# Identity matmuls in two pauses of the first batch's attention

### What is the reference?

```python
# q, k, v: (4, 8, 576, 64)
q_s = softmax(q, axis=-1)
k_s = softmax(k, axis=2)                      # over the 576 positions
kv = np.einsum('bhsd,bhse->bhde', k_s, v)
x = np.einsum('bhsd,bhde->bhse', q_s, kv)     # then (2304, 512)

gate = 1.0 / (1.0 + np.exp(-(x @ w_gate)))    # w_gate, w_val: (512, 1536)
x = (gate * (x @ w_val)) @ w_out              # w_out: (1536, 512)

e = argmax(x @ route, axis=1)                 # 8 experts, capacity 576
out[i] = prob[i, e] * (np.maximum(x[i] @ w1[e], 0) @ w2[e])
```

### What was edited?

`keep_busy` issues float32 matmuls of the 128 by 128 identity by itself into the first 128 columns of `gate_ps`. `take` waits until VectorE has read the last "B" out of that bank. Six of them stand ahead of the last pair's "C", eight ahead of the first "X". Nothing reads what they write, and the first tile's gate starts its sum anew in the same bank.

```diff
+        BUSY_AHEAD_OF = {("C", 3): 6, ("X", 0): 8}
...
+            def keep_busy(times):
+
+                take(gate_ps, k_shifted, PAIRS)
+                for _ in range(times):
+                    pe.matmul(gate_ps[:, 0:P], ident[:, :], ident[:, :], start=True, stop=True)
+
             pe.wait_ge(consts_set, POOL_CONSTS)
             pe.wait_ge(dve_consts, DVE_CONSTS)
             for kind, p in FIRST_ATTENTION:
+                if (kind, p) in BUSY_AHEAD_OF:
+                    keep_busy(BUSY_AHEAD_OF[kind, p])
                 if kind == "X":
                     x_of(0, p)
                 else:
```

### Where does the old version spend its time?

The page is one execution under the profiler, slowest core; times in us unless marked ns, Lnnn a source line. Parts: engine busy times, 40 slices in busy tenths (PEclk is TensorE's granted clock), DMA queues, the critical chain, the costliest instruction groups (busy, mean ns, idle before and its releaser), DMA issues.

```text
span 768.7 us, 11439 instructions
## 1 busy us (share of the span) xinstructions
PE 727.6 (95%) x4292; PEld 656.8 (85%) x4292; DVE 382.1 (50%) x849; ACT 292.8 (38%) x507; POOL 270.2 (35%) x240
## 2 busy tenths in 40 slices
PE   1889999999989999999999999999997999999996
PEld 1689999999889988898899989998986998998984
DVE  8745433543377645676444437723862342442532
ACT  2656643113344433543521132432543333433432
POOL 4567641221343332343322232153463442241202
PEclk9999999999999999999999999999999999999998
DMA  9982299900112111121010002222105543351331
GB/s 206 277 277 52 50 121 138 242 6 1 42 40 54 47 35 53 47 47 32 5 38 1 1 1 96 99 52 78 42 1 142 201 107 107 130 169 62 110 123 48
DMA packets 87989, 64.94 MB, mean 84 GB/s; under 512 B 47364, under 2 KB 77576, under 8 KB 87816
## 3 DMA queue, kind: packets, MB, share of 16 engines
q1 hardware_dynamic: 83592, 54.85, 30.2%
q0 software_dynamic: 4352, 9.49, 4.0%
HBM read 49.32 MB, written 15.00 MB: 84 GB/s over the span
## 4 chain that ended last, share of the span: by engine, by line
PE 87%; DVE 5%; DMA 2%; issue 2%; ACT 2%; POOL 1%; SPq 0%; POOLq 0%; DVEq 0%; ACTq 0%
PE val_ps L1083 9%; PE val_ps L1085 9%; PE val_ps L1084 9%; PE gate_ps L1083 8%; PE gate_ps L1085 8%; PE gate_ps L1084 8%; PE acc_ps L1154 7%; PE acc_ps L1156 6%; PE acc_ps L1155 6%; PE acc_ps L1252 3%; PE acc_ps L1251 3%; PE acc_ps L1253 3%; PE attn_ps L1112 1%; DVE k_part L832 1%; PE misc_ps L1130 1%
## 5 line engine op out<-in xcount | busy, mean ns | idle before, releaser
L553 POOL TENSOR_TENSOR h_lo<-h_act,h_hi 128x384 fp32r<-128x384 f32 x72 | 84.7, 1177 | 272.9 <-ACT h_hi L713 272.9
L964 DVE TENSOR_TENSOR h_act<-val_ps,h_act 128x384 f32<-128x384 f32 x72 | 40.0, 556 | 183.6 <-PE val_ps L1085 183.5
L713 ACT ACTIVATE h_hi<-h_act 128x384 fp32r<-128x384 f32 x72 | 37.8, 525 | 241.8 <-DVE h_act L964 241.8
L897 DVE SCALAR_TENSOR_TENSOR product_buf<-row_buf,wr_all 128x512 bf16<-128x512 f32 x144 | 120.8, 882 | 0.6 <-ACT row_buf L685 0.5
L1083 PE MATMUL val_ps<-x_hi,wv_hi 128*128 128x384 f32 x288 | 99.4, 345 | 0.0
L1083 PE MATMUL gate_ps<-x_hi,wg_hi 128*128 128x384 f32 x288 | 98.3, 341 | 0.0
L1085 PE MATMUL val_ps<-x_hi,wv_lo 128*128 128x384 f32 x288 | 97.3, 338 | 0.0
L1084 PE MATMUL val_ps<-x_lo,wv_hi 128*128 128x384 f32 x288 | 96.9, 337 | 0.0
L1085 PE MATMUL gate_ps<-x_hi,wg_lo 128*128 128x384 f32 x288 | 96.8, 336 | 0.0
L1084 PE MATMUL gate_ps<-x_lo,wg_hi 128*128 128x384 f32 x288 | 96.6, 335 | 0.0
L1154 PE MATMUL acc_ps<-wo_hi,h_hi 128*128 128x512 f32 x216 | 89.3, 414 | 0.0
(11 more groups left out here) (187 smaller groups left out, 1493.8 us busy)
## 6 DMA issues: line engine op xcount, KB each, us to landing
w_raw<-in_moe_w SPq DMA_DIRECT2D x36, 512.0 KB, 6.5
k_buf<-in_k SPq DMA_DIRECT2D x16, 288.0 KB, 3.2
q_buf<-in_q SPq DMA_DIRECT2D x32, 144.0 KB, 3.8
v_buf<-in_v SPq DMA_DIRECT2D x32, 144.0 KB, 3.9
moe_rows<-row_buf SPq DMA_DIRECT2D x18, 256.0 KB, 2.2
out_rows<-zeros SPq DMA_DIRECT2D x1, 4608.0 KB, 23.5
wg_raw<-in_moe_w_gate SPq DMA_DIRECT2D x6, 512.0 KB, 8.0
wv_raw<-in_moe_w_val SPq DMA_DIRECT2D x6, 512.0 KB, 7.2
```

The source lines that it names most:

```text
L553: pool.tensor_tensor(h_lo[:, s, :], h_act[:, s, :], h_hi[:, s, :].bitcast(F32), ALU.subtract).then_inc(h_lo_set, 1)
L713: act.activation(h_hi[:, s, :], h_act[:, s, :], ACT.Copy).then_inc(h_hi_set, 1)
L897: dve.scalar_tensor_tensor(out=product_buf[:, x % 2, :], in0=row_buf[:, g, :], scalar=1.0, in1=wr_all[:, e, :], op0=ALU.mult, op1=ALU.mult ...
L964: dve.tensor_tensor(h_act[:, s, :], val_ps[:, 0:T], h_act[:, s, :], ALU.mult).then_inc(gated, 1)
```

### What were the times without the change?

| | |
|---|---|
| time, median of 3 | 773.35 us |
| profiled execution | 770.29 us |
| its span | 768.7 us |
| TensorE busy | 727.6 us, 95% |
| VectorE busy | 382.1 us, 50% |
| ScalarE busy | 292.8 us, 38% |
| GpSimd busy | 270.2 us, 35% |
| TensorE's share of the chain that ended last | 87% |

### Faster or slower?

Change in run time: -0.23%.

In 15 paired executions each the kernel took 770.06 us (767.92 to 772.78) against 771.91 us (770.31 to 774.32) for the kernel before. The ratio is 0.9977, 95% interval 0.9967 to 0.9987: 1.8 us faster, 0.23%.

The account below looks back on a forecast made before the run. The prediction took TensorE at its lower clock as the chain for most of 22 to 37 us. Fillers' delay against faster products starts the first tile 1.5 to 2 us sooner, all behind moving equally: 771.7 us, range 769.4 to 775.0.

Parts of the forecast that it names:

- The level rises near 28 to 30 us instead of 36.5: TensorE before the first tile: without the pauses of 0.99 and 1.31 us the clock comes up near 28 to 30 us.
- Six matmuls cost an estimated 2.9 us and their delay is hidden: Last pair's sum: six fillers take 2.9 us cold, end one to two microseconds late, before VectorE's queue gets there.
- Eight cost 1.9 us at the upper level and push the first product from 31.86 to about 32.5: Ahead of the first product: eight fillers, 1.9 us warm, move its start from 31.86 to about 32.5 us.
- The four products take some 3 us instead of 5.3, held by the evictions: Four products before the first tile: some 3 us after the change, 5.3 us before, with evictions between them holding them.
- All behind moves as much: After the first tile, 1.5 to 2 us sooner: everything moves equally, since the next wait hangs on that tile's result.
- Sometimes the low stretch after 47 us changes too, worth up to 1.6 us: TensorE after the 1.88 us wait at 45.93: the low-clock stretch sometimes changes too, worth up to 1.6 us.
- The other side, 775.3 us, if the fillers run at the lower level and bring no rise: Before the first tile: cold fillers, first product near 35.5 us, tile 1.9 us late; slower by over 0.3% had chance 0.15.
- The size: Whole kernel: 771.7 us predicted, first tile 1.5 to 2 us sooner; chance 0.31 of faster by over 0.3%, 0.54 within.

### Why was the prediction right?

The main cause: TensorE reaches its upper level, 2.4 GHz, ahead of the four 384-column products before the first tile ("X") instead of in the middle of them. The products took 0.81 to 0.91 us each, instead of 1.65 us for the first and 1.19 us for the last. From the first product's start to the first gate matmul it was 3.09 us instead of 4.97 us (4.55 us in a second profiled execution of the kernel before), and the first product itself started only 0.16 us later. The first tile thus starts 1.3 to 1.7 us sooner, counted from the last pair's transpose near 15 us, ahead of both groups of fillers. The paired executions give 770.06 us for 771.91 us, a ratio of 0.9977.

The same count for every kernel that was run, one profiled execution each but for two of the kernel before and two with the eight alone:

| fillers | first gate matmul behind the transpose, us | start of the first tile, us | time against the kernel before, 95% interval, us |
|---|---|---|---|
| none (kernel before) | 21.89, 21.48 | | |
| six and eight | 20.17 | 1.3 to 1.7 sooner | 1.0 to 2.5 faster |
| three and four | 20.61 | 0.9 to 1.3 sooner | 0.6 to 2.9 faster |
| the eight alone | 20.97, 21.12 | 0.4 to 0.9 sooner | 1.2 faster to 0.6 slower |
| the six alone | 20.98 | 0.5 to 0.9 sooner | 1.4 to 3.2 faster |
| six and eight, of 16 columns | 24.89 | 3.0 to 3.4 later | 2.6 to 5.6 slower |

In four of the five changed kernels the shift at the first tile lies within what was measured. The six alone gained more than their trace shows at this point.

- **The level rises near 28 to 30 us instead of 36.5.** Right in this kernel: the same 24 passes took 1.57 us at 24.65 and 0.92 us at 28.64. What counts most is that it comes before the products: with three and four fillers the rise came only near 32 us, the products took 0.81 to 0.91 us all the same, and the ratio was 0.9977 too. In its trace the tile started 0.4 us later than with all fourteen.
- **Six matmuls cost an estimated 2.9 us and their delay is hidden.** Right: 2.93 us where all ran at the lower level, 2.56 us here. VectorE started on the last block 16.29 us behind the transpose, 16.27 us before. Its queue was full until then.
- **Eight cost 1.9 us at the upper level and push the first product from 31.86 to about 32.5.** The cost is right, 1.98 us. The push is not: 0.33 us of the 32.35 us in the trace is a later start of everything, and the first product moved by 0.16 us instead of 0.6 us.
- **The four products take some 3 us instead of 5.3, held by the evictions.** They took 3.09 us up to the gate, with 0.53 us of it a wait for VectorE's x_lo. The 5.3 us of before is too long: the rows give 4.97 us to the same point. This error and that of the push have opposite signs and cancel, so that the sum fits better than its terms, which is luck.
- **All behind moves as much.** Right. From the first tile to the end of the sixth, near 519 us, the leads stand unchanged within 0.1 us in both traces with the eight alone (0.9 and 0.8 us at the start, 0.9 us at the end, against the first execution of the kernel before), with three and four (1.3 us) and with narrow fillers (3.0 us late). Only the execution of this kernel that was profiled lost its 1.7 us on the way, in a wait of VectorE near 121 us that is 2.3 us longer than in seven other profiled executions. The median of 15 does not show such a loss.
- **Sometimes the low stretch after 47 us changes too, worth up to 1.6 us.** It is there in six of the eight profiled executions and worth 1.5 us. It is missing in one of the two of the kernel before and in the one with the six alone.
- **The other side, 775.3 us, if the fillers run at the lower level and bring no rise.** It did not happen here, but it is real. With fillers of 16 columns TensorE paid 2.74 and 3.49 us for them, the third product was the first to gain, and the kernel took 775.38 us.
- **The size.** Predicted was 1.65 us below the time of before, measured was 1.8 us (interval about 1.0 to 2.5 us), which is a lead of 1.3 to 1.7 us within its error. The time itself was 770.06 us and not 771.7 us mostly because the kernel before measured 771.91 us in the pairs and not 773.35 us, which says nothing about the reasoning.

What stays open is why the six alone, ratio 0.9970 (0.9958 to 0.9982), beat the eight alone, 0.9996 (0.9984 to 1.0008), by more than 2 us, though their traces start the first tile at the same point. The trace of the six alone lacks the low stretch behind the first tile's wait, and both traces of the eight have it; this is worth 1.5 us. Whether the six alone avoid it more often was not measured: one trace can't tell, since the unchanged kernel shows both. So it isn't shown either that all of the gain of any of these kernels is the earlier start; a part can come from low stretches further on.

A gain of this size hides in the spread of one execution. Besides that stretch, a second one near 536 us cost 1.6 us in one of eight traces. The Trainium skill, "TensorE: Matmul & The Clock Gate", section "The HAM clock gate", says that the point at which a kernel leaves the lower level differs from run to run. The traces agree: in the two executions of the unchanged kernel the rise came in the last product and at the third.

### What carries over to other kernels?

Filling a pause pays only where work on the path still runs at the lower level behind it. First find that work by comparing equal instructions in the timeline (here 1.65 us and 0.81 us), then make the level rise just ahead of it, at a place where another engine hides what the filler costs. A filler's cost has to be read in its own shape from the trace: the narrow one here cost nearly the same and brought nothing. For effects below the worth of one low stretch, compare medians of a dozen executions or more (with 11 or 12 the intervals here reached about 1 us to either side), and use single traces only for the mechanism.

### What did the runs show of the hardware?

- At the lower level a float32 identity matmul of 16 columns cost 0.22 us a pass and one of 128 columns 0.24 us; the weight load had a median of 333 ns in both. Other widths were not tried.
- With the narrow fillers TensorE was recorded as busy without a break for 20 us and stayed at its lower level for 18 of them. With 128 columns in the same places it was as unbroken and rose after 8 us with six and eight, after 12 us with three and four. Here the busy time in the trace was thus no sign that the clock would come up.
- The granted clock of the profile does not show the lower level at the start. It reads 1.00 in the stretch of the kernel before in which the products took 1.65 us, and falls only for the later low stretch. At the end it falls again, to 0.50 from 765 to 770 us, where TensorE has no matmul. The mean granted clock of an execution can thus not be turned into time lost. These are the windows of the kernel before (stretch, its length, busy us and instructions of each engine, granted clock, DMA share, GB/s):

```profile
30.00:35.00 5.00, 3.69 (x9) 1.74 (x8) 3.52 (x9) 3.25 (x11) 4.45 (x2) 1.00 1.10 327
...
45.00:50.00 5.00, 4.07 (x16) 4.10 (x17) 2.26 (x4) 0.00 (x0) 4.28 (x2) 0.71 1.09 360
```
